# Angles carried over block borders by a one-row transfer, and a state that is only scaled at a frame border

## The diff under test

The running sum of the angle no longer starts anew in each frame. From the second frame on both blocks use `upto_t`, and the last row of the block before (already reduced to a fraction of a turn) is moved by a transfer inside SBUF to partition 0 and added to the first row of the block that follows, before its running sum (`carry_angle`). The reduced angles are written over `th`, in place of being kept in the cosine tile alone. The state then needs no turn at a border. Its decay is the product of three rows: the exponential of the sum of the old frame's last row, that of the minus sum of the new frame's first row, and that of the first row's own log; they go through DRAM, come back element by element as head by dimension, and are copied once more to the sine rows (`decay_dram`, `decay`). `totals_of`, `own_totals`, `hop_sum`, `hop_phase`, `hop_exp`, `hop_sin_cos` and `turn_state` are gone. The copy of a frame's last attention rows (`y_evacuate(f - 1, 3)`) is issued on ScalarE in step s = 1 of the next frame, where it was issued in s = 2.

```diff
@@ -302,6 +298,27 @@
             for f in range(NF):
                 sp.wait_ge(qkv_dma[f], 48)
                 sp.sem_inc(qkv_here, 1)
+
+            def carry_row(n, source):
+
+                sp.wait_ge(phi_ready, n + 1)
+                if n >= 2:
+                    sp.wait_ge(carried, n - 1)
+                sp.dma_start(carry[:, :], source[P - 1:P, :]).then_inc(carry_dma, 16)
+
+            for f in range(1, NF):
+                carry_row(2 * f - 1, half(th, f - 1, 1))
+                sp.wait_ge(exp_ready, 2 * f + 1)
+                sp.dma_start(decay_dram[f - 1, 0:1, :], half(aa, f - 1, 1)[P - 1:P, :]).then_inc(decay_rows, 16)
+                sp.dma_start(decay_dram[f - 1, 1:2, :], half(t1, f, 0)[0:1, :]).then_inc(decay_rows, 16)
+                sp.dma_start(decay_dram[f - 1, 2:3, :], half(lr, f, 0)[0:1, :]).then_inc(decay_rows, 16)
+                carry_row(2 * f, half(th, f, 0))
+                sp.wait_ge(decay_rows, 48 * f)
+                for i in range(3):
+                    sp.dma_start(decay[0:D, f - 1, i, :], decay_dram[f - 1, i, :].rearrange("(h d) -> d h", d=D),
+                                 allow_slow_non_contiguous=True).then_inc(decay_low, 16)
+                sp.wait_ge(decay_low, 48 * f)
+                sp.dma_start(decay[SINE:DP, f - 1, :, :], decay[0:D, f - 1, :, :]).then_inc(decay_here, 16)
             sp.wait_ge(bases, 1)
             for i in range(AHEAD, RING):
                 sp.dma_start(raw[i], w_in[i, :, :]).then_inc(w_dma[i], 16)
@@ -444,33 +458,20 @@
                 table(EXPS)
                 act.wait_ge(tau_ready, parts(f, j))
                 act.wait_ge(L_ready, 2 * f + (j + 1))
+                if f >= 1 and j == 0:
+                    A(half(lr, f, 0)[0:1, :], half(lr, f, 0)[0:1, :], ACT.Exp)
                 for b in range(B):
                     A(half(aa, f, j, b), sums(f, j, 0)[:, b, :], ACT.Exp)
                     x = A(half(t1, f, j, b), sums(f, j, 0)[:, b, :], ACT.Exp, scale=-1.0)
                 x.then_inc(exp_ready, 1)
 
-            def hop_exp(f):
-                table(EXPS)
-                act.wait_ge(hop_sums, 2 * f - 1)
-                A(hop[:, 0, :], hop[:, 0, :], ACT.Exp).then_inc(hop_decay, 1)
-
-
             def sin_cos(f, j):
                 table(TRIG)
                 act.wait_ge(phi_ready, 2 * f + (j + 1))
-                A(two(sn, j), two(ph, j), ACT.Sin, scale=TWO_PI).then_inc(phi_abs, 1)
-                act.wait_ge(phi_abs, 4 * f + (2 * j + 1))
-                A(two(ph, j), two(ph, j), ACT.Abs).then_inc(phi_abs, 1)
-                act.wait_ge(phi_abs, 4 * f + (2 * j + 2))
+                A(two(ph, j), half(th, f, j), ACT.Abs).then_inc(phi_abs, 1)
+                A(two(sn, j), half(th, f, j), ACT.Sin, scale=TWO_PI)
+                act.wait_ge(phi_abs, 2 * f + (j + 1))
                 A(two(ph, j), two(ph, j), ACT.Sin, scale=-TWO_PI, bias=half_pi[:, 0:1]).then_inc(trig_ready, 1)
-
-            def hop_sin_cos(f):
-                act.wait_ge(hop_phi, f)
-                A(hop[:, 3, :], hop[:, 2, :], ACT.Sin, scale=TWO_PI).then_inc(hop_abs, 1)
-                act.wait_ge(hop_abs, 2 * f - 1)
-                A(hop[:, 2, :], hop[:, 2, :], ACT.Abs).then_inc(hop_abs, 1)
-                act.wait_ge(hop_abs, 2 * f)
-                A(hop[:, 2, :], hop[:, 2, :], ACT.Sin, scale=-TWO_PI, bias=half_pi[0:DP, 0:1]).then_inc(hop_trig, 1)
 
             def q_evacuate(f, g):
                 act.wait_ge(transposed, 8 * f + (g + 1))
@@ -513,8 +514,10 @@
                     q_evacuate(f, s)
                     if f >= 1:
                         k_evacuate(f, s)
-                if step >= 4 and step % 2 == 0:
+                if step >= 4 and step % 2 == 0 and (s != 2 or f == 0):
                     y_evacuate((step - 4) // 8, (step - 4) % 8 // 2)
+                if f >= 1 and s == 1:
+                    y_evacuate(f - 1, 3)
                 n = f + 2
                 if f + 1 < NF:
                     if s == 0:
@@ -529,7 +532,6 @@
                     if s == 4:
                         exps(f + 1, 0)
                         exps(f + 1, 1)
-                        hop_exp(f + 1)
                         table(TRIG)
                     if s == 5 and n + 1 < PARTS:
                         squares(n + 1)
@@ -537,7 +539,6 @@
                         sin_cos(f + 1, 0)
                     if s == 7:
                         sin_cos(f + 1, 1)
-                        hop_sin_cos(f + 1)
                 for t in LOGITS_AT.get(step - 8 * (NF - 1), ()):
                     xT_evacuate(t)
             table(EXPS)
@@ -619,8 +620,6 @@
             dve.sem_inc(y_lo, YB_FREE)
             dve.sem_inc(g_all, G_FREE)
             dve.wait_ge(consts, 1)
-            TT(own[:, :], ident[0:DP, 0:D], ident[0:DP, SINE:DP], ALU.add).then_inc(own_ready, 1)
-            dve.wait_ge(own_ready, 1)
@@ -657,40 +656,29 @@
                 dve.wait_ge(lnr_clipped, n + 1)
                 TT(lr_part, lr_part, t1_part, ALU.subtract).then_inc(lnr_ready, 1)
 
-            def reduce_angle(out_ap, source, steps, n, ready):
-
-                TS(out_ap, source, ROUND, ROUND, ALU.add, ALU.subtract).then_inc(steps, 1)
-                dve.wait_ge(steps, n + 1)
-                TT(out_ap, source, out_ap, ALU.subtract).then_inc(ready, 1)
-
             def phase(f, j):
                 if not (isinstance(f, int) and f == 0):
                     dve.wait_ge(rot_ready, 8 * f + (4 * j - 4))
                 dve.wait_ge(Th_ready, 2 * f + (j + 1))
-                reduce_angle(by_b(two(ph, j)), sums(f, j, 1), phi_steps, 2 * f + j, phi_ready)
-
-            def own_totals(i, f):
-
-                dve.wait_ge(totals_made, 2 * f + (i - 1))
-                if i == 1:
-                    dve.wait_ge(hop_sums, 2 * f - 1)
-                TT(totals[:, :].rearrange("p (b h d) -> p b h d", b=B, d=D),
-                   CUM[0:DP, :, 0:UW].rearrange("p b (h d) -> p b h d", d=D),
-                   own[:, None, None, :].to_broadcast([DP, B, H, D]), ALU.mult).then_inc(totals_out, 1)
-
-            def hop_sum(i, f):
-                dve.wait_ge(totals_out, 2 * f + (i - 1))
-                dve.tensor_reduce(hop[:, i, :], heads(totals[:, :]), AX_X, ALU.add).then_inc(hop_sums, 1)
-
-            def hop_phase(f):
-                dve.wait_ge(hop_sums, 2 * f)
-                reduce_angle(hop[:, 2, :], hop[:, 1, :], hop_steps, f - 1, hop_phi)
+                TS(by_b(two(ph, j)), sums(f, j, 1), ROUND, ROUND, ALU.add, ALU.subtract).then_inc(phi_steps, 1)
+                dve.wait_ge(phi_steps, 2 * f + (j + 1))
+                TT(by_b(half(th, f, j)), sums(f, j, 1), by_b(two(ph, j)), ALU.subtract).then_inc(phi_ready, 1)
+
+            def carry_angle(f, j):
+
+                n = 2 * f + (j - 1)
+                dve.wait_ge(theta_ready, parts(f, j))
+                dve.wait_ge(carry_dma, 16 * n)
+                first_row = half(th, f, j)[0:1, :]
+                STT(first_row, carry[:, :], TWO_PI, first_row, ALU.mult, ALU.add).then_inc(carried, 1)
 
             def hop_factors(f):
-                dve.wait_ge(hop_decay, f)
-                dve.wait_ge(hop_trig, f)
-                TT(hop[:, 4, :], hop[:, 0, :], hop[:, 2, :], ALU.mult)
-                TT(hop[:, 5, :], hop[:, 0, :], hop[:, 3, :], ALU.mult).then_inc(hop_ready, 1)
+
+                dve.wait_ge(decay_low, 48 * f)
+                dve.wait_ge(decay_here, 16 * f)
+                TT(hop[:, 0, :], decay[:, f - 1, 0, :], decay[:, f - 1, 1, :], ALU.mult).then_inc(hop_steps, 1)
+                dve.wait_ge(hop_steps, f)
+                TT(hop[:, 1, :], hop[:, 0, :], decay[:, f - 1, 2, :], ALU.mult).then_inc(hop_ready, 1)
 
             def rotate(f, g):
 
@@ -733,22 +721,16 @@
             def shift_state(f, b):
 
                 c, h = slice(b * UW, (b + 1) * UW), slice(b * H, (b + 1) * H)
-
-                def bc(i):
-                    return hop[:, i, h][:, :, None].to_broadcast([DP, H, D])
-
                 if b == 0:
                     dve.wait_ge(hop_ready, f + 1)
-                dve.wait_ge(turned, 2 * f + (b + 1))
-                TT(heads(wtmp[:, :]), heads(UB[0:DP, 0:UW]), bc(5), ALU.mult)
-                TT(heads(w0[:, c]), heads(w2[:, c]), bc(4), ALU.mult).then_inc(shift_steps, 1)
-                dve.wait_ge(shift_steps, 2 * f + (b + 1))
-                TT(w0[:, c], w0[:, c], wtmp[:, :], ALU.add).then_inc(state_out, 1)
+                dve.wait_ge(state_out, U_FREE + 6 * f + (5 if b else 3))
+                TT(heads(w0[:, c]), heads(w2[:, c]), hop[:, 1, h][:, :, None].to_broadcast([DP, H, D]),
+                   ALU.mult).then_inc(state_out, 1)
 
             def attend(f, nxt):
                 for s in range(2, 10):
-                    if s == 4 and nxt is not None:
-                        own_totals(0, nxt)
+                    if s == 7 and nxt is not None:
+                        phase(nxt, 1)
                     if s < 8:
                         k_evacuate(f, s)
```

(62 more changed lines are left out.)

## What the kernel has to compute

```python
mag = np.sqrt(a_re * a_re + a_im * a_im)
scale = np.minimum(mag, 0.999) / (mag + 1e-06)
a_re_n, a_im_n = (a_re * scale, a_im * scale)
for t in range(S):
    ar, ai = (a_re_n[:, :, t, :, None], a_im_n[:, :, t, :, None])
    new_re = ar * S_re - ai * S_im
    new_im = ar * S_im + ai * S_re
    kv = np.einsum('bhd,bhe->bhde', k[:, :, t], v[:, :, t])
    S_re, S_im = (new_re + kv, new_im)
    y[:, :, t] = np.einsum('bhd,bhde->bhe', q[:, :, t], S_re)
...
x = y.transpose(0, 2, 1, 3).reshape(B * S, H * D)
x = _moe_ref(x, ...)     # top 1 of 8 experts, relu between two products
x = _moe2_ref(x, ...)    # two products, max(h, 0) + alpha * min(h, 0) between
```

## Baseline

| what | before |
| --- | --- |
| time, median of 3 | 544.12 us |
| the profiled execution: its own time / its span | 545.21 us / 543.4 us |
| busy over the span: TensorE, VectorE, ScalarE | 468.0, 356.9, 272.4 us |
| first border, 49.9 to 92.6 us (42.7 us): TensorE, VectorE, ScalarE busy, clock | 35.5, 34.5, 29.5 us, 1.00 |
| first border, VectorE: first block's angle ready / its next operation but the pipeline's starts | 64.65 us / 67.78 us |
| 92.6 to 99.1 us: TensorE busy, clock | 6.5 us, 0.74 |
| second border, 99.1 to 133.3 us (34.2 us): TensorE, VectorE busy, clock | 33.0, 24.5 us, 1.00 |
| last frame and gate logits, 133.3 to 166.3 us: TensorE busy | 32.6 us |
| routing and scatter, 166.3 to 200 us: TensorE busy | 5.2 us |
| experts and MLP, 200 to 543 us: TensorE busy | 334.2 us |

### Profiler output for the unedited kernel

One profiled execution on the slowest core, in us unless ns is written; L12 is line 12 of the kernel. 1 busy time (PEld: TensorE's weight loads), 2 busy tenths in 40 slices (PEclk: granted clock), 3 DMA queues, 4 the chain that ended last, 5 costly groups with the idle time before them and its releaser, 6 DMA issues.

```text
span 543.4 us, 9953 instructions
## 1 busy us (share of the span) xinstructions
PE 468.0 (86%) x3752; PEld 417.9 (77%) x3752; DVE 356.9 (66%) x568; ACT 272.4 (50%) x431; POOL 43.9 (8%) x53
## 2 busy tenths in 40 slices
PE   0539986999994049999999999999999999999995
PEld 0337765777994039999999998899988998899984
DVE  2588797588425227777777776878748787487750
ACT  5996757683345026666666664343333434334212
POOL 3000000000002890000000000000002000110002
PEclk9969999999996559999999999999999999999998
DMA  8970000000000478666766665233314333220001
GB/s 324 421 300 2 3 1 1 1 2 2 2 3 17 161 237 297 181 193 199 210 202 197 205 191 162 87 117 96 108 59 146 116 93 111 74 103 0 1 0 60
DMA packets 22177, 63.68 MB, mean 117 GB/s; under 512 B 2928, under 2 KB 4464, under 8 KB 22128
## 3 DMA queue, kind: packets, MB, share of 16 engines
q1 hardware_dynamic: 20592, 58.27, 33.1%
q0 software_dynamic: 1536, 4.74, 2.3%
HBM read 58.27 MB, written 4.74 MB: 116 GB/s over the span
## 4 chain that ended last, share of the span: by engine, by line
PE 76%; DVE 6%; DMA 5%; issue 4%; POOL 3%; ACT 2%; SPq 2%; DVEq 0%; POOLq 0%; ACTq 0%
PE banks L1160 15%; PE banks L1158 15%; PE banks L1159 15%; PE banks L1168 7%; DMA vv<-v_rows 4%; PE banks L1169 4%; PE banks L1005 3%; POOL rows_by_slot L377 3%; PE banks L993 2%; PE banks L996 2%; PE banks L957 2%; PE banks L1024 2%; PE banks L1027 1%; PE banks L1053 1%; PE banks L1152 1%
## 5 line engine op out<-in xcount | busy, mean ns | idle before, releaser
L877 DVE TENSOR_TENSOR w_lo<-raw_early,w_hi 128x768 fp32r<-128x768 f32 x84 | 80.0, 956 | 31.1 <-ACT w_hi L551 30.1
L596 ACT ACTIVATE g_hi<-g_all 128x512 fp32r<-128x512 f32 x48 | 30.3, 632 | 118.4 <-DVE g_all L930 116.0
L551 ACT ACTIVATE w_hi<-raw_early 128x768 fp32r<-128x768 f32 x84 | 70.4, 844 | 33.6 <-PE banks L1169 33.1
L1158 PE MATMUL banks<-w_hi,g_hi 128*128 128x384 f32 x192 | 65.1, 339 | 0.5 <-DVE g_lo L932 0.5
L1168 PE MATMUL banks<-h_hi_lo,w_hi 128*128 128x448 f32 x192 | 64.0, 378 | 1.3 <-DVE h_hi_lo L893 1.3
L1160 PE MATMUL banks<-w_hi,g_lo 128*128 128x384 f32 x192 | 65.0, 339 | 0.0
L1159 PE MATMUL banks<-w_lo,g_hi 128*128 128x384 f32 x192 | 64.9, 338 | 0.0
L932 DVE TENSOR_TENSOR g_lo<-g_all,g_hi 128x512 fp32r<-128x512 f32 x48 | 33.2, 693 | 44.2 <-ACT g_hi L596 44.2
L1158 PE MATMUL banks<-ys_hi,w_hi 128*128 128x512 f32 x144 | 56.1, 390 | 1.2 <-DVE ys_lo L907 1.2
L1160 PE MATMUL banks<-ys_hi,w_lo 128*128 128x512 f32 x144 | 57.1, 397 | 0.0
L1159 PE MATMUL banks<-ys_lo,w_hi 128*128 128x512 f32 x144 | 56.8, 394 | 0.0
(11 more groups left out here) (167 smaller groups left out, 972.3 us busy)
## 6 DMA issues: line engine op xcount, KB each, us to landing
raw_early<-weights SPq DMA_DIRECT2D x84, 384.0 KB, 3.6
raw_late<-weights SPq DMA_DIRECT2D x28, 384.0 KB, 3.5
xq<-q_rows SPq DMA_DIRECT2D x3, 776.0 KB, 16.3
xq<-rows_by_slot SPq DMA_DIRECT2D x12, 194.0 KB, 4.0
kk<-k_rows SPq DMA_DIRECT2D x3, 768.0 KB, 17.8
vv<-v_rows SPq DMA_DIRECT2D x3, 768.0 KB, 19.1
aa<-a_re_rows SPq DMA_DIRECT2D x2, 768.0 KB, 10.4
th<-a_im_rows SPq DMA_DIRECT2D x2, 768.0 KB, 11.7
```

Of the source, the lines that this page charges most:

```text
L551: A(wh[:, slot, :], raw[slot], ACT.Copy).then_inc(w_hi, 1)
L596: A(gh[:, c % GBUF, :], gg[:, c % GBUF, :], ACT.Copy).then_inc(g_hi, 1)
L877: TT(wl[:, slot, :], raw[slot], wh[:, slot, :].bitcast(F32), ALU.subtract).then_inc(w_lo, 1)
L1158: MM(o, lhsT=whi, rhs=mhi, start=first, stop=False)
```

## Forecast, written ahead of the run

TensorE was taken as the chain at the second border, VectorE at the first from 66 us. Savings of 16.4 us against 2.7 us added and 5 us of waits gave -8.7 us, so 535.4 us, range 528 to 543.

## On the chip

Run time went down by 1.6%.

The kernel after took 535.19 us, the median of 4 runs (534.49 to 535.94), and the kernel before 544.30 us beside it (4 runs, 543.81 to 544.75): a ratio of 0.9837, 95% interval 0.9824 to 0.9850, or 9.1 us less. The forecast was 535.4 us. A second set of 5 runs of the kernel after, on another occasion, gave 535.65 us and 0.9827 (0.9804 to 0.9851).

The account below looks back on a forecast made before the run.

Parts of the forecast that it names:

- TensorE late at the second border: Second border, TensorE as the chain: one set of totals, 2.6 us, and two turning products, 1.3 us, removed.
- TensorE early at the second border: Second border, TensorE as the chain: the log set of totals, four pieces of 0.65 us, 2.6 us removed.
- VectorE at the first border: First border, VectorE the chain from 66 us: a product, a reduce, tiny steps and two state operations removed, about 3.3 us.
- TensorE at the first border: First border: of TensorE's removed work only the log set of totals lies on the chain, 2.6 us.
- Waits for the transfers, 5 us: Both borders: decay transfers of 11 to 12 us lose 1 us at the first, 3 at the second; carries 1 us.
- The copy of the last attention rows, 2.5 us and 1.5 us of clock: TensorE's 3.25 us wait, ended by the copy at 91.97 us: one step earlier returns 2.5 us, perhaps 1.5 of clock.
- The feared 553 us: Strongest slower case: four-byte pieces take some 10 us longer, VectorE waits at both borders, about 553 us; slower given 0.12.

## Looking back

### Why the prediction was right

The kernel went from 544.3 to 535.2 us, and 535.4 us was forecast. The main cause is the new way over a frame border, which takes work off TensorE and VectorE where each of them sets the pace: off TensorE late in the second border, where 3.9 us of it put back as idle products made the kernel 3.7 us slower, and off VectorE at the first. With it alone, the copy of the attention rows left where it was, the kernel took 538.5 us (0.9889 of the kernel before, 0.9872 to 0.9907), so it is worth 6.0 us. The copy, issued one step earlier, gives the rest, 2.8 us. The sum was right and several terms of it were not; that they cancelled was luck.

**TensorE late at the second border: right.** The forecast was that the totals of the angles and the two turning products, 3.9 us, lie on the chain. With idle products of that length put back the kernel took 539.3 us (0.9898, 0.9874 to 0.9922), 3.7 us more than without.

**TensorE early at the second border: too much.** The totals of the logs were taken as 2.6 us on the chain there. Put back as idle products they cost 1.3 us (536.9 against 535.7 us, with intervals that meet), 1.69 us by the trace. After the change ScalarE's list sets the pace between the two borders: with the last frame's squares moved to where ScalarE and VectorE are idle, the kernel took 532.4 us, and this stretch was 2.96 us shorter.

**VectorE at the first border: about right.** A product and a reduce for the totals, tiny steps and two state operations, some 3.3 us, were to go and 0.95 us to come for the carried row. From the first block's angle to the masked scores of step 8 the kernel before took 18.03 us and the one after 15.77 us, 2.3 us less. This is read from the two traces; no run puts VectorE's part back by itself.

**TensorE at the first border: too much.** The totals of the logs were taken as 2.6 us on the chain, against 0.85 us more for the one-row exponential that the decays need, so 1.75 us less. From the tangent product to the first angle one profile of the kernel after was 1.0 us shorter than before, another 0.7 us longer; counted from the last input's landing they were 1.1 and 0.2 us shorter. With the row's 0.85 us added back the totals gave 1.9 and 1.0 us of the 2.6. With the totals gone TensorE's wait at this place grew from 1.3 to 2.2 us, since it is VectorE's turned tiles that it needs next. And in six of ten profiles with this wait the clock fell from 2.4 to 1.2 GHz behind it, which costs 1.67 us in this stretch; with the totals there, or idle products in the wait, it stayed at 1.00 in all four. The totals had been keeping TensorE busy, and that was not counted. How much of the 1.67 us reaches the end is open: the times with and without the idle products can't be told apart.

**Waits for the transfers, 5 us: none.** This is the term that was furthest off. The three element-wise loads of the decays and the copy behind them were put at 11 to 12 us from the angle, with 12 and 9 us until VectorE wants them. They took 7.2 us at the first border (64.97 to 72.2 us), the loads landing in a median of 2.5 us and the copy in 1.7 us, and VectorE asked after 12.9 and 11.8 us. They were there 5.7 and 4.9 us before. With all the transfers of the decays taken out the kernel took 534.9 us, 0.9825 (0.9810 to 0.9839), the same as with them. The carried row, which had the least slack, came 1.4 and 0.4 us ahead of its use. The feared 553 us rested on more than 20 us for what took 7.2 us.

**The copy of the last attention rows, 2.5 us and 1.5 us of clock: too much.** Moved alone in the kernel before it gave 1.4 us (543.2 us, 0.9975, 0.9963 to 0.9986), and 2.8 us beside the rest of the change. Two costs were left out. The copy stands ahead of a table load and the inverses in ScalarE's list, so the wait partly moves there. And the edit also moves the copy of the last frame, where it stands ahead of a gate copy that the chain needs: with that one put back the last stretch was 0.82 us shorter. Of the clock, the low stretch (0.74 from 92.6 to 99.1 us) moved forward (0.66 from 85 to 90 us) and did not go.

**One small cost was not named.** The second block's running sum of angles now stands behind step 6's products of masked scores and values, and TensorE idles ahead of these: 0.51 us at the first border and 0.71 us at the second. They start 0.1 us after ScalarE's copy of the attention rows ends, which frees their bank. Before, the sum stood ahead of them and no wait shows there.

```profile
109.37 0.49 ACT L487 ACTIVATE xq<-banks 128x384 f32<-128x384 f32 x1
...
109.97 0.32 PE L997 MATMUL banks<-vv,scores 128*64 128x48 f32 x4 [0.71 <-issue]
```

No kernel tried it the other way round.

By stages (from the tangent product to the first border's first angle, from there to the second border's, and from there to the routing): the new way over the border gave +0.7 us (or -1.0 us where the clock held), -2.9 us and -3.2 us, and the copy -3.4 us in the second stage and +0.4 us in the third (-0.4 us at the second border, +0.8 us at the end), together -8.4 or -10.0 us, around the 9.1 us that the times show. Waits that were too dear by 5 us stood against gains that were too large by about as much. The time was forecast well; the gains were right in kind, about half of them wrong in size, and the waits for the transfers did not exist.

### What to carry to other kernels

When work leaves an engine, look at what it did for its surroundings: products that filled a wait kept TensorE's clock up, and without them the clock fell in six of ten profiles, which cost 1.67 us in the stretch behind. Such a cost must be counted over a stretch whose start does not depend on the clock itself. A small copy moved forward in an engine's list must be followed in both directions, to what it frees and to what now stands behind it, and at the last turn of the loop by itself. A short chain of small transfers can be laid beside computation at the price of their latency alone; count from the event that starts it to the instruction that asks for it before fearing it.

### What the runs showed of the hardware

- Three loads of 768 four-byte pieces each, from a row in DRAM to 48 partitions, took 0.57 us each to issue (1.72 us for three), and all had landed when the queue went on at 70.45 us, 3.2 us after the last issue ended. From the start of its issue one took 2.5 us in the median and 3.7 us at most, where a contiguous chunk of 384 KB took a median of 3.6 us.
- An operation on one partition costs like one on 128: 0.84 us on ScalarE against 0.85 us, and 0.94 us on VectorE for the carried row against 0.94 to 0.96 us for whole tiles of the same 768 columns.
- After a wait of 2.2 us (1.8 us in one profile) TensorE went on at 1.2 GHz in some executions and at 2.4 GHz in others, and the stretch around it took either 18.4 or 16.8 us, with nothing between. In the kernel before and in the one with the copy moved alone, where it waited 1.3 us at that place, the clock was 1.00.
